# A tile's gate exponents in one product from the fifth tile on, with mask and column term laid out beforehand

**Profiler page.** How to read it: one execution, slowest core, us unless ns; L and a number is a source line. 1 busy time by engine, 2 the same in 40 slices (tenths; PEclk the granted TensorE clock), 3 DMA queues, 4 the chain that set the end, 5 groups by cost and what they waited for, 6 DMA issues and landing times.

```text
span 358.6 us, 7531 instructions
## 1 busy us (share of the span) xinstructions
PE 346.0 (96%) x2908; PEld 304.2 (85%) x2908; DVE 197.9 (55%) x450; ACT 165.2 (46%) x378; POOL 64.4 (18%) x82
## 2 busy tenths in 40 slices
PE   8999999999899999999998889999999999999996
PEld 3688888899789889888888789789898989898985
DVE  5888998867986877868846427412123212141212
ACT  5376768556687775765844336422121212121210
POOL 4256444121022220000024523310000000000000
PEclk9999999999999999999999899999999999999999
DMA  5968546100311510310013313100001000010001
GB/s 149 268 211 237 181 116 157 49 0 2 72 61 46 133 46 2 80 54 4 0 30 103 82 37 95 54 3 0 0 2 73 2 0 0 2 73 2 0 0 73
DMA packets 12290, 22.38 MB, mean 62 GB/s; under 512 B 1472, under 2 KB 8640, under 8 KB 12256
## 3 DMA queue, kind: packets, MB, share of 16 engines
q1 hardware_dynamic: 12256, 21.92, 21.7%
HBM read 17.59 MB, written 1.97 MB: 55 GB/s over the span
## 4 chain that ended last, share of the span: by engine, by line
PE 87%; DVE 4%; issue 3%; ACT 2%; POOL 1%; DMA 1%; SPq 1%; DVEq 0%; POOLq 0%; ACTq 0%
PE psS L1652 17%; PE psB L1361 17%; PE psBcell L1361 15%; PE psS L1361 8%; PE psS L1388 4%; PE psBcell L1414 3%; PE psBcell L1574 3%; PE psBcell L1557 2%; PE psB L1574 2%; PE psB L1557 2%; PE psBcell L1406 2%; PE psS L1450 2%; PE psS L1457 1%; PE psS L1452 1%; PE psB L1426 1%
## 5 line engine op out<-in xcount | busy, mean ns | idle before, releaser
L1652 PE MATMUL psS<-w_ch_hi,rT_lo 128*128 128x320 f32 x144 | 44.5, 309 | 0.0
L1652 PE MATMUL psS<-w_ch_lo,rT_hi 128*128 128x320 f32 x144 | 44.4, 309 | 0.0
L1652 PE MATMUL psS<-w_ch_hi,rT_hi 128*128 128x320 f32 x144 | 44.3, 308 | 0.0
L1350 DVE SCALAR_TENSOR_TENSOR rT_lo<-psB,rT_hi 128x512 fp32r<-128x512 f32 x18 | 12.4, 692 | 50.8 <-ACT rT_hi L964 50.8
L1350 DVE SCALAR_TENSOR_TENSOR rT_lo<-psBcell,rT_hi 128x512 fp32r<-128x512 f32 x18 | 12.4, 692 | 45.5 <-ACT rT_hi L964 45.5
L874 ACT ACTIVATE pr<-psS,negmax 128x768 f32<-128x768 f32 (+5 forms) x48 | 30.1, 639 | 9.9 <-issue 5.0
L964 ACT ACTIVATE rT_hi<-psB 128x512 fp32r<-128x512 f32 x18 | 10.8, 599 | 51.7 <-PE psB L1361 51.7
L964 ACT ACTIVATE rT_hi<-psBcell 128x512 fp32r<-128x512 f32 x18 | 10.8, 599 | 49.7 <-PE psBcell L1361 49.7
L633 POOL TENSOR_TENSOR w_ch_lo<-raw,w_ch_hi 128x640 fp32r<-128x640 f32 (+1 forms) x10 | 16.8, 1677 | 78.7 <-ACT w_ch_hi L725 78.6
L1361 PE MATMUL psS<-ks,qs 128*128 128x512 f32 (+3 forms) x128 | 29.2, 353 | 0.4 <-DVE qs L1134 0.4
L1220 DVE TENSOR_REDUCE negmax<-psS 128x1 f32<-128x768 f32 (+5 forms) x48 | 27.5, 616 | 2.5 <-PE psS L1547 2.5
(11 more groups left out here) (307 smaller groups left out, 885.0 us busy)
## 6 DMA issues: line engine op xcount, KB each, us to landing
kq<-in_k_q SPq DMA_DIRECT2D x24, 160.0 KB
ks<-ks SPq DMA_DIRECT2D x6, 384.0 KB, 4.4
vone<-in_v SPq DMA_DIRECT2D x12, 164.0 KB
knat<-in_kn SPq DMA_DIRECT2D x12, 160.0 KB
sig<-in_og SPq DMA_DIRECT2D x6, 320.0 KB, 6.0
raw<-in_w_ch SPq DMA_DIRECT2D x6, 320.0 KB, 3.0
out_x<-fin SPq DMA_DIRECT2D x12, 160.0 KB, 1.9
raw<-in_w_tok SPq DMA_DIRECT2D x4, 384.0 KB, 3.3
```

Of the source, the lines that this page charges most:

```text
L1350: nc.vector.scalar_tensor_tensor(rT[t % RR][1][:, :], ps[:, :], 0.0, as_f32(rT[t % RR][0][:, :]), ALU.max, ALU.subtract).then_inc(free(key ...
L1652: last = nc.tensor.matmul(ps[:, 512 * (a % 2):512 * (a % 2) + D], lw, rw, start=(m == 0 and j == 0), stop=(m == CM - 1 and j == 2))
```

**Old kernel.**

| | before |
|---|---|
| time, median of 3 | 359.67 us |
| profiled execution: its own time | 360.44 us |
| its span in the profile | 358.6 us |
| TensorE busy | 346.0 us (96%) |
| VectorE busy | 197.9 us (55%) |
| ScalarE busy | 165.2 us (46%) |
| GpSimd busy | 64.4 us (18%) |
| start of the score products of tiles 6, 7 and 8 in the chain of waits | 39.02, 44.51, 50.00 us |
| query/exponent steps of tile 4 (`egrow`) start in the chain of waits | 25.70 us |
| GpSimd's last step on the gates' parts of chunk 2 | 22.37 us, 0.75 us long |
| SyncE's issue of one `vone` load | 0.43 us |
| input of one tile | two `kq` loads of 160 KB, `knat` 160 KB, `vone` 164 KB |

**Task.**

```python
for t in range(S):
    m_new = np.maximum(f_gate[:, :, t] + m, i_gate[:, :, t])
    f_stab = np.exp(f_gate[:, :, t] + m - m_new)
    i_stab = np.exp(i_gate[:, :, t] - m_new)
    m = m_new
    C = f_stab[..., None, None] * C + i_stab[..., None, None] * np.einsum('bhd,bhe->bhde', vt, kt)
    n = f_stab[..., None] * n + i_stab[..., None] * kt
    h_tilde = np.einsum('bhde,bhe->bhd', C, qt)
    denom = np.maximum(np.abs(np.einsum('bhd,bhd->bh', n, qt)[..., None]), 1.0)
    y[:, :, t] = 1.0 / (1.0 + np.exp(-o_gate[:, :, t])) * h_tilde / denom
```

**Patch.**

- A new buffer `rowx` (two copies) holds a right operand of 128 rows for a whole chunk. It starts as a copy of `selx` (two DMAs of 128x2048 bfloat16, 0.5 MB each). For each chunk from the third on, three small DMAs lay the chunk's row term (16 heads x 128 positions) in three of its rows.
- The left operand `gc_parts` gets a third plane, and constants in its rows 48 to 127. `selx` gets mask constants (`late_b`) in its rows 64 to 127. One product over the 128 rows is then the column term plus the mask, and with `rowx` the row term too. A tile's left half and right half of 64 positions use different planes, so a bank takes two products of 256 columns.
- Tiles 0 and 1 stay as they were; tiles 2 and 3 make column term and mask in one pass and keep the four row products; tiles 4 to 11 have the one pass alone.
- GpSimd gets more constants to write, and a third small step for each chunk's parts; ScalarE fills `selx` in four steps instead of two.

```diff
...
         causal_b = sb("causal_b", [P, P], BF16)
+        late_b = sb("late_b", [P, HALF], BF16)
         tie = sb("tie", [P, E, E])
...
         gc_cut = tok_reg("gc_cut", [GR, 2, S], BF16)
-        gc_parts = tok_reg("gc_parts", [P, 2, S], BF16)
+        gc_parts = tok_reg("gc_parts", [P, 3, S], BF16)
         sig = main("sig", [P, NT, D])
...
         raw = [raw_reg(f"raw{r}", [P, WP]) for r in range(RW)]
+        row_reg = Region(w_reg.end - 2 * 2 * BH * P, 2 * 2 * BH * P)
+        rowx = [row_reg(f"rowx{r}", [P, BH * P], BF16) for r in range(2)]
...
         sel_ok = sem("sel_ok")
+        late_ok = sem("late_ok")
+        rows_in = [sem(f"rows_in{r}") for r in range(2)]
         selx_ok = sem("selx_ok")
...
         NCONST = 4
+        ROWS_FROM, ROW_DMAS = 2, 3 * 16
         NPADS = 2 * RA + RC
...
+            def row_load(c):
+
+                r = c % 2
+                sp.wait_ge(rows_in[r], 16 + ROW_DMAS * (c // 2 - 1))
+                sp.wait_ge(parts_ok, 2 * c)
+                if c >= ROWS_FROM + 2:
+                    after_pe(sp, ("expo", B * (c - 2) + B - 1))
+                for k_ in range(3):
+                    sp.dma_start(rowx[r][GR + k_:GR + k_ + 1, :].rearrange("p (h t) -> p h t", h=BH),
+                                 gc_parts[BH * k_:BH * (k_ + 1), 0, c * P:(c + 1) * P]).then_inc(rows_in[r], 16)
+
             for t in range(NT):
...
                     sp.dma_start(sig[:, part, :], og[:, part, :]).then_inc(og_in[j], 16)
+                if t == B:
+                    sp.wait_ge(selx_ok, 2 * B)
+                    for r in range(2):
+                        sp.dma_start(rowx[r][:, :], selx[:, :]).then_inc(rows_in[r], 16)
+                if t % 2 and t > 2 * B:
+                    row_load(t // 2)
                 if t in LOAD_AT:
...
                                         base=-BH * k_, pattern=[[-1, BH]], channel_multiplier=1).then_inc(sel_ok, 1)
+            nc.gpsimd.memset(late_b[:, :], 0.0).then_inc(late_ok, 1)
+            pool.wait_ge(late_ok, 1)
+            nc.gpsimd.affine_select(out=late_b[:, :], in_=late_b[:, :], compare_op=ALU.is_gt, fill=NEG, base=HALF,
+                                    pattern=[[1, HALF]], channel_multiplier=-1).then_inc(late_ok, 1)
             nc.gpsimd.memset(ident[:, :], 0.0).then_inc(vprep, 1)
...
                 nc.gpsimd.memset(z[:, PAIRS * HD1:CW], 0.0).then_inc(pads_zero, 1)
+
+            masks = [gc_parts[:, 1 + k_, P:S].rearrange("p (c t) -> p c t", t=P) for k_ in range(2)]
+            pool.wait_ge(parts_zero, 1)
+            nc.gpsimd.affine_select(out=masks[0][:, :, 0:HALF], in_=masks[0][:, :, 0:HALF], compare_op=ALU.not_equal,
+                                    fill=1.0, base=HALF - 1, pattern=[[0, CHUNKS - 1], [1, HALF]],
+                                    channel_multiplier=-1).then_inc(parts_zero, 1)
+            pool.wait_ge(parts_zero, 2)
+            nc.gpsimd.memset(masks[0][HALF:P, :, HALF:P], 1.0).then_inc(parts_zero, 1)
+            pool.wait_ge(parts_zero, 3)
+            nc.gpsimd.affine_select(out=masks[1], in_=masks[1], compare_op=ALU.not_equal, fill=1.0, base=-1,
+                                    pattern=[[0, CHUNKS - 1], [1, P]], channel_multiplier=-1).then_inc(parts_zero, 1)
+            pool.wait_ge(parts_zero, 4)
+            nc.gpsimd.memset(gc_parts[HALF // 2:HALF, 1:3, P:S], 1.0).then_inc(parts_zero, 1)
+            pool.wait_ge(parts_zero, 5)
+
             def gate_left(part):
...
                 pool.wait_ge(cut_ok, 2 * part)
-                nc.gpsimd.tensor_tensor(gc_parts[0:GR, :, cols], gc_left[:, :, cols], gc_cut[:, :, cols], ALU.add)\
+                nc.gpsimd.tensor_tensor(gc_parts[0:GR, 0:2, cols], gc_left[:, :, cols], gc_cut[:, :, cols], ALU.add)\
+                    .then_inc(parts_ok, 1)
+                nc.gpsimd.tensor_tensor(gc_parts[0:GR, 2, cols], gc_left[:, 1, cols], gc_cut[:, 1, cols], ALU.add)\
                     .then_inc(parts_ok, 1)
...
             act.wait_ge(sel_ok, 4)
+            act.wait_ge(late_ok, 2)
             for b in range(B):
                 heads = slice(b * H, (b + 1) * H)
-                nc.scalar.activation(selx[:, b * H * P:(b + 1) * H * P].rearrange("p (a h t) -> p a h t", a=PAIRS, h=2),
-                                     sel[:, heads].rearrange("p (h a) -> p a h", h=2).unsqueeze(3)
-                                     .to_broadcast([P, PAIRS, 2, P]), ACT.Copy).then_inc(selx_ok, 1)
+                own = selx[:, b * H * P:(b + 1) * H * P]
+                nc.scalar.activation(own[0:HALF, :].rearrange("p (a h t) -> p a h t", a=PAIRS, h=2),
+                                     sel[0:HALF, heads].rearrange("p (h a) -> p a h", h=2).unsqueeze(3)
+                                     .to_broadcast([HALF, PAIRS, 2, P]), ACT.Copy).then_inc(selx_ok, 1)
+                nc.scalar.activation(own[HALF:P, :].rearrange("p (x t) -> p x t", t=HALF),
+                                     late_b[HALF:P, :].unsqueeze(1).to_broadcast([HALF, 2 * H, HALF]), ACT.Copy)\
+                    .then_inc(selx_ok, 1)
...
                 dve.wait_ge(parts_zero, 1)
-                nc.vector.scalar_tensor_tensor(gc_parts[0:GR, :, cols], cut, block2[:, :], left, ALU.mult, ALU.add)\
+                nc.vector.scalar_tensor_tensor(gc_parts[0:GR, 0:2, cols], cut, block2[:, :], left, ALU.mult, ALU.add)\
                     .then_inc(parts_ok, 1)
...
                 ps = claim(("expo", t))
-                pe.wait_ge(selx_ok, b + 1)
-                pe.wait_ge(parts_ok, c + 1)
+                pe.wait_ge(selx_ok, 2 * (b + 1))
+                pe.wait_ge(parts_ok, 2 * c + 1)
+                if c >= ROWS_FROM:
+                    pe.wait_ge(rows_in[c % 2], 16 + ROW_DMAS * (c // 2))
                 for j in range(2):
...
                     heads = selx[:, b * H * P:(b + 1) * H * P].rearrange("p (a h t) -> p a h t", a=PAIRS, h=2)
-                    nc.tensor.matmul(ps[:, bank], gc_parts[:, 1, cols], heads[:, :, j, :],
-                                     start=True, stop=False, skip_group_check=True)
-                    nc.tensor.matmul(ps[:, bank], causal_b[:, :], ident_b[:, :].unsqueeze(1).to_broadcast([P, PAIRS, P]),
-                                     start=False, stop=False, skip_group_check=True)
+                    if c == 0:
+                        nc.tensor.matmul(ps[:, bank], gc_parts[:, 1, cols], heads[:, :, j, :],
+                                         start=True, stop=False, skip_group_check=True)
+                        nc.tensor.matmul(ps[:, bank], causal_b[:, :],
+                                         ident_b[:, :].unsqueeze(1).to_broadcast([P, PAIRS, P]),
+                                         start=False, stop=False, skip_group_check=True)
+                    else:
+                        if c >= ROWS_FROM:
+                            heads = rowx[c % 2][:, b * H * P:(b + 1) * H * P].rearrange("p (a h t) -> p a h t", a=PAIRS, h=2)
+                        for k_ in range(2):
+                            part = slice(HALF * k_, HALF * (k_ + 1))
+                            last = nc.tensor.matmul(ps[:, bank].rearrange("p (a t) -> p a t", a=PAIRS)[:, :, part],
+                                                    gc_parts[:, 1 + k_, cols], heads[:, :, j, part],
+                                                    start=(k_ == 0), stop=(c >= ROWS_FROM and k_ == 1),
+                                                    skip_group_check=True)
+                        if c >= ROWS_FROM:
+                            continue
                     for a in range(PAIRS):
...
                 ps = claim(("egrow", t))
-                pe.wait_ge(parts_ok, c + 1)
+                pe.wait_ge(parts_ok, 2 * c)
                 for a in range(PAIRS):
...
```

**Forecast.** The prediction took TensorE to set the pace in the recurrence stage, with VectorE close behind. Its terms, 3.9 + 0.6 - 0.9 - 0.4, gave about 3.2 us saved: 356.4 us, range 353.3 to 360.0 us.

**Outcome.** Slower: a run takes 1.3% more time than it did.

| | before | changed |
|---|---|---|
| time, median | 358.95 us (4 runs, 358.17 to 359.70) | 364.75 us (4 runs, 361.28 to 367.54) |
| profiled execution: its own time / its span | 360.44 / 358.6 us | 367.54 / 365.8 us |
| mean granted clock of the profiled execution | 0.995 | 0.985 |
| TensorE busy | 346.0 us | 343.0 us |
| first score products start | 11.10 us | 12.01 us |

The changed kernel takes 1.0131 times the time of the kernel before (95% interval 1.0095 to 1.0167), 4.7 us more by that ratio. The profiled execution of the changed kernel is the longest of its four, so its losses are larger than the median's; the ratio above leaves that execution out and rests on the other three.

What follows compares the result with a forecast made beforehand.

Steps and rivals of the forecast that it cites:

- The expected wait at the fifth tile: Fifth tile: first row transfers land near 27 us, product due at about 25.3; minus 0.9 us net of the tile's saving.
- the copies' price: Copying the selector twice adds 1.05 MB, 3.8 us at 273 GB/s, ahead of the fourth tile's input and first row transfers.
- The later row transfers: Row transfers after the first follow a tile's loads closely and cost perhaps 0.4 us.
- The saving itself: Recurrence stage: 0.5 to 0.6 us a tile over seven tiles, 3.9 us, and some 0.6 us from third and fourth.
- The shared bank: Transposes behind the exponents share a bank with the query decay, which ScalarE reads; they could wait some 0.25 us.
- The forecast's figure for VectorE: Recurrence stage: VectorE busy 5.0 us a tile, against 4.6 us that TensorE would then need.
- The way to the other side: Row transfers land 1 to 2 us late for every tile pair, copies hold up the fourth tile: 362 us; slower 0.16.

**Why the prediction was wrong.**

Forecast: 356.4 us, faster. Measured: 364.75 us, slower by a ratio of 1.0131 (1.0095 to 1.0167).

**The main cause: TensorE waits for the small row transfers.** In the profiled execution there are four such waits, 7.4 us, of which 4.5 us are at the fifth tile, from 26.5 to 31.0 us; behind it the granted clock is 0.50 up to 37 us, which costs 2.9 us (from the fifth tile's exponents to the sixth tile's scores it took 9.16 us, and 6.30 us at full clock in the kernel that issues one selector copy after the first rows). With the row transfers and their waits left out and all else kept, the kernel took 359.34 us, as long as the kernel before on the same chip (ratio 1.0000, 0.9975 to 1.0025). With the single pass, and so the row transfers, from the seventh tile on instead of the fifth it took 360.46 us (ratio 1.0031).

- **The expected wait at the fifth tile.** The forecast had the rows landing near 27 us for a product due at 25.3, 1.7 us of wait. They landed at 30.9 for a product due at 26.5. The mechanism was right, rows queued behind bytes issued earlier, but its size was off by a factor of over two: with one of the two copies that fill `rowx` from the selector (0.52 MB) issued after the rows the wait was 1.4 us and the median 361.38 us. The forecast put the copies' price at their bytes ahead of the fourth tile's input. That input came in time; only the rows, made at the last moment, could not bear the delay.
- **The later row transfers**, forecast at 0.4 us in all, cost 2.9 us of waits (1.39, 0.54 and 0.93 us). The parts of a chunk are ready about 3.5 us before the product is due (at 40.4 for 43.9 us in the seventh tile's case), but from the start of the first issue to the landing of the last row it took 4.65 us there. The forecast counted an issue at 0.43 us; these took up to 0.60 us each, and the rows landed 2.4 to 3.5 us after their issue began, where the trace before had 1.9 to 2.0 us for the small loads of the gates.
- **The clock was in no term of the sum.** The kernel before never idles for long in this stage, so its rows show 1.00 throughout. The changed kernel's executions have mean granted clocks of 0.985 to 0.995 for 367.54 to 361.28 us. The shortest, 361.28 us at 0.995, is 1.6 us over executions of the kernel before at the same mean clock (359.7 us); the others add longer waits or lower clocks to that. With TensorE kept busy on zeros through the wait at the fifth tile, the clock stayed at 1.00 to 42 us: without the idling there was no low clock at that place. The Trainium skill, "TensorE: Matmul & The Clock Gate", section "What's actually happening", says that the throttled state is the default and activity releases it; the trace agrees, with 0.50 after 4.5 us of idling.
- **The start was not in the sum either.** The first exponents start at 10.61 instead of 9.70 us, since GpSimd writes the new mask constants while VectorE runs the gates' first chain, which takes 5.5 us instead of 3.9; the gates arrived 0.7 us sooner, or the start would be later still. Without those writes, and without new transfers, the kernel took 356.70 us (ratio 0.9952, 0.9931 to 0.9973), 1.3 us less than with them in executions of equal clock. The Trainium skill, "SBUF — State Buffer", section "Who interferes with whom", says that VectorE's `cast` and `tensor_scalar` can take a port that it shares with GpSimd, for a whole instruction, and whoever comes second waits. The trace agrees: the cast took 0.84 instead of 0.28 us and the `tensor_scalar` 0.71 instead of 0.22, while the neighbouring `scalar_tensor_tensor` stayed at 0.48.
- **The saving itself** was forecast at 3.9 us over the seven tiles after the fifth, 0.5 to 0.6 us each out of 0.88, and at 0.6 us for the third and fourth. TensorE's work did shrink as forecast: a tile's exponents are four products of 256 columns in place of 1.31 us. With the row transfers left out, the last eight tiles were 1.45 us faster together (42.49 instead of 43.94 us from the fourth tile's scores to the twelfth's), the last seven of these 1.04 us, and the third and fourth 0.44 us. Two things took the rest.
  - **The shared bank.** The wait for ScalarE's read of the bank that transposes and query decay share was forecast at 0.25 us. It is there in every tile, and the list of waits says 0.25 us, but that is counted from the end of the overlapping products: from start to start only 0.46 of the 0.88 us come through, and the five tiles in which this is the only wait took 5.09 instead of 5.49 us.
  - **VectorE.** The other three took 5.85, 5.75 and 5.45 us, because VectorE empties a bank late (TensorE waits up to 0.55 us for it). The forecast's figure for VectorE, 5.0 us a tile, was right as busy time (4.97 us on average); what failed is that an average was taken for a limit on each tile. Where VectorE was late, its step before that one took 0.99 to 1.32 us in place of 0.49, having started before GpSimd's step was over; whether the step that the change adds on GpSimd is the cause stays open.

The profiled execution adds up in the main: 1.9 us saved in the stage, 0.9 us later start, 7.4 us of waits and 2.9 us of low clock make 9.3 us more; the last tile's scores start 7.2 us later. Of the difference of 2.1 us, 1.5 us are waits that the lateness of the rows replaced: TensorE's waits for ScalarE's read fall from 2.2 to 1.2 us, those for VectorE from 1.0 to 0.5 us, against the kernel without row transfers.

The way to the other side that the forecast named, rows landing late for every pair of tiles and 362 us, was close to what happened; slower had a chance of 0.16. Its second half, copies that hold up the fourth tile, did not occur: no tile waited for its input.

**What to carry to other kernels.**

A transfer whose source is computed shortly before its use has little slack: add up the last producer's end, every issue, the flight and what lies in the queue ahead of it, and compare that with the moment when the consumer is due, tile by tile. When work is taken from the engine that sets the pace, look for what ends last in each single tile: here that was the read of a shared bank in five tiles and VectorE in three, and an average of busy time showed neither. Measure such a wait from start to start, not by the idle time that is listed. And setup work on an engine with time to spare, as GpSimd's constants were, can still lengthen a critical chain on another: some of VectorE's steps took three times as long meanwhile.

**What the runs showed of the hardware.**

- A wait as short as 1.3 us was followed by a low clock in one execution (0.61 over the next 4.2 us), and one of 2.9 us ahead of the first exponents in another (0.57 over the next 4.0 us); one of 1.55 us at the same place was not (1.00). The mean clock varies from execution to execution of one kernel: the kernel with the second copy later had 360.08 us at a mean clock of 0.999 and 365.35 us at 0.985.
- The kernel before itself comes in two lengths, 358.1 to 358.5 us at a mean clock of 0.998 to 1.00 and 359.7 to 360.0 us at 0.993 to 0.995. In its profile the low stretch is between 200 and 225 us (0.93), far from the change.
- A transfer of 4 KB in 16 pieces took SyncE 0.51 to 0.60 us to issue in the changed kernel. It landed 2.4 us after the start of its issue at the least, 2.9 us in the median and 5.9 us at the fifth tile, where the DMA engines were 0.86 busy. With the second copy moved away the longest was 3.1 us, but one issue took 1.64 us.
- VectorE's `scalar_tensor_tensor` on two float32 inputs in SBUF (128x320) took 0.99 to 1.32 us in the kernel without row transfers where 0.2 to 1.0 us were left of a `tensor_tensor` on GpSimd when it started, and 0.49 to 0.53 us where 0.05 to 0.18 us were left.
